# Attention prepared for two heads at once, mask rows by transfer, and gate logits made where heads are turned back

## The diff under test

Similarities, the choice of centroids and the mask rows are made for two heads at once. The raw q and k of a pair of heads are loaded once more, one head in each half of the partitions, and multiplied by a block of centroids that is zero where head and centroids don't belong together. The one-hot rows of both heads and of q and k are laid 32 apart, so that six transposes serve a pair; one ScalarE pass with a scale and a bias for each partition makes all mask rows, and transfers carry them to where the scores read them. Turning back is now a product with a block that has two unit matrices (which adds the halves) and the head's eight columns of the gate weights (which gives its share of the logits). GpSimd adds these shares up; the gating stage is gone, rows of x are stored head by head, and GpSimd makes the first expert's weight chunks, all eight before it adds the last head's logits.

```diff
 def similarities(pp, tiles):                     # TensorE
-    raw = q_raw if t < QT else k_raw
-    last = pe.matmul(sims[:, t * C:(t + 1) * C], raw[0:D, slot, (t % QT) * P:(t % QT + 1) * P], cT, start=True, stop=True)
+    raw = (q_pair, k_pair)[t % 2]
+    last = pe.matmul(sims[:, t * 2 * C:(t + 1) * 2 * C], raw[:, t // 2 * P:(t // 2 + 1) * P], cT, start=True, stop=True)
 def hot_transposes(pp):
-    for t in range(2 * QT):
-        rows = slice(0, C) if t < QT else slice(32, 32 + C)
-        last = pe.transpose(hot_T[rows, (t % QT) * P:(t % QT + 1) * P], one_hot[:, t, :], ident_bf[:, :])
+    for t in range(QT):
+        last = pe.transpose(hot_T[:, t * P:(t + 1) * P], one_hot[:, 4 * t:4 * t + 4, :].rearrange("p a c -> p (a c)"), ident_bf[:, :])
-def transpose_back(g, half):
-    for j in range(GT):
-        last = pe.transpose(bank[:, 6, j * P:(j + 1) * P], o_T[:, j * P:(j + 1) * P], ident[:, :])
+def turn_back(g, half):
+    w = back_w[:, bass.ds(g, 1), :].rearrange("p g w -> p (g w)")      # 64 + 8 columns
+    for j in range(GT):
+        last = pe.matmul(x_ps[:, j, :], o_T[:, j * P:(j + 1) * P], w, start=True, stop=True)
 def score(pp, g, n, slot, qt):
     for lo, hi in ((0, 512), (512, S)):
-        pe.matmul(ps[:, lo:hi], q_hi[0:K, slot, cols], k_hi[0:K, slot, lo:hi], start=True, stop=False)
+        pe.matmul(ps[:, lo:hi], q_hh[:, slot, at], k_hl[:, slot, lo:hi], start=True, stop=False)
+    if qt == 0:
+        pe.wait_ge(s_qlm, g + 1)
+        pe.wait_ge(s_khm, g + 1)
+        pe.wait_ge(s_mask[slot], (pp + 1) * 32)
     for lo, hi in ((0, 512), (512, S)):
-        last = pe.matmul(ps[:, lo:hi], q_lh[:, slot, cols], k_hl[:, slot, lo:hi], start=False, stop=True)
+        last = pe.matmul(ps[:, lo:hi], q_lm[0:D + C, slot, at], k_hm[0:D + C, slot, lo:hi], start=False, stop=True)
-def gate_logits(i):
...
-for t in range(T):                               # 48 transposes, 12 products, 12 transposes back
-    for k in range(DK):
-        last = pe.transpose(gT_ps[t % 2][:, k * P:(k + 1) * P], x_tiles[:, t, k * P:(k + 1) * P], ident[:, :])
...

-def split_q(g, turn, slot):                      # ScalarE
-    act.activation(q_hi[0:D, slot], q_raw[0:D, slot], ACT.Copy).then_inc(s_qhi, 1)
-def mask_rows(g, slot):
-    act.activation(q_hi[D:D + C, slot], hot_T[0:C, 0:S], ACT.Copy).then_inc(s_mask, 1)
+def make_mask_rows(pp):
+    act.activation(hot_rows[:, :], hot_T, ACT.Identity, scale=mask_line[:, 0:1], bias=mask_line[:, 1:2]).then_inc(s_hotr, 1)

-def mask_rows(g, slot):                          # VectorE
-    dve.tensor_scalar(k_hi[D:D + C, slot], hot_T[32:32 + C, 0:S], MASKED, -MASKED, ALU.mult, ALU.add).then_inc(s_kmask, 1)
-def sum_head(g, half):
-    dve.tensor_reduce(o_sum[:, :, :], o_ps, AX_X, ALU.add).then_inc(s_osum, 1)
-def store_head(g, half):
-    dve.tensor_tensor(x_tok[:, tiles, bass.ds(g, 1), :].rearrange("p q g d -> p q (g d)"), o_sum[:, :, :],
-                      row_inv[:, tiles].unsqueeze(2).to_broadcast([P, GT, D]), ALU.mult).then_inc(s_x, 1)
+def scale_x(g, stored, slot, half):
+    dve.tensor_tensor(x_head[:, slot, tiles, :], x_ps, row_inv[:, tiles].unsqueeze(2).to_broadcast([P, GT, XW]), ALU.mult).then_inc(s_x, 1)

+def add_logits(g, slot):                         # GpSimd
+    pool.tensor_tensor(logits[:, tiles, :], logits[:, tiles, :], x_head[:, slot, :, D:XW], ALU.add).then_inc(s_logit, 1)
+for c in range(C1):                              # after the last split_v
+    first_expert(pool, c)                        # one multiplication by 1 and one subtraction of 128x1024
+add_logits(G - 2, 0)
+for c in range(C1, HELD):
+    first_expert(pool, c)
+add_logits(G - 1, 1)

+def mask(g, pp, slot):                           # SyncE's transfers
+    sp.wait_ge(s_hotr, pp + 1)
+    for m, at in ((q_lm, 32 * slot), (k_hm, 64 + 32 * slot)):
+        sp.dma_start(m[D:D + C, slot, :].bitcast(F32), hot_rows[at:at + C, :]).then_inc(s_mask[slot], 16)
...
 for c in range(STAGES):
     load_chunk(c, w1_v[c, :, 0])
-sp.wait_ge(s_x, 2 * H)
-store_rows(0, 0, QT)
...
+store_head(G - 3, 1)
+store_head(G - 2, 0)
 for c in range(C1):
     load_chunk(C1 + c, w2_v[c, :, 0])
+store_rows(G - 1, 1, 0, GT, 2 * G - 1)
+store_rows(G - 1, 1, GT, QT, 2 * G)
```

More of the change, by code:

```diff
@@ L77, in attention_moe_gate @@
         before_e = sb("before_e", [P, E, E], F32)
-        wg_sb = sb("wg_sb", [P, DK, E], F32)
+        logits = sb("logits", [P, T, E], F32)
         gate = sb("gate", [P, T], F32)
@@ L120, in attention_moe_gate @@
         x2T_b = sb("x2T_b", [P, 2, DK, 4 * P], F32R)
+        att = ExitStack()
+        sb("first_expert_weights", [P, HELD, 2, CH], F32R, att)
+        c_minus = sb("c_minus", [P, 4 * QT, C], F32, att)
+        cen_rows = sb("cen_rows", [P, 2, D], F32, att)
+        cen_sq = sb("cen_sq", [P, D], F32, att)
+        cen_n = sb("cen_n", [P, 8], F32, att)
+        cen_pair = sb("cen_pair", [P, PAIRS, 2, C], F32, att)
+        mask_line = sb("mask_line", [P, 2], F32, att)
+        back_w = sb("back_w", [P, G, XW], F32, att)
+        q_pair = sb("q_pair", [P, S], F32, att)
+        k_pair = sb("k_pair", [P, S], F32, att)
+        q_raw = sb("q_raw", [P, 2, S], F32, att)
+        k_raw = sb("k_raw", [P, 2, S], F32, att)
+        v_raw = sb("v_raw", [P, 2, QT, D], F32, att)
+        v_split = sb("v_split", [P, 2, QT, 2, D], F32R, att)
+        q_hh = sb("q_hh", [P, 2, S], F32R, att)
+        k_hl = sb("k_hl", [P, 2, S], F32R, att)
+        q_lm = sb("q_lm", [P, 2, S], F32R, att)
+        k_hm = sb("k_hm", [P, 2, S], F32R, att)
+        hot_rows = sb("hot_rows", [P, S], F32, att)
+        probs = sb("probs", [P, 2, S], F32, att)
+        o_T = sb("o_T", [P, HALF], F32, att)
+        x_head = sb("x_head", [P, 2, QT, XW], F32, att)
+        neg_max = sb("neg_max", [P, 2], F32, att)
+        row_sum = sb("row_sum", [P, 2, QT], F32, att)
+        row_eps = sb("row_eps", [P, QT], F32, att)
+        row_inv = sb("row_inv", [P, QT], F32, att)
+        sim_max = sb("sim_max", [P, 4 * QT], F32, att)
+        sim_is_max = sb("sim_is_max", [P, 4 * QT, C], F32, att)
+        sim_idx = sb("sim_idx", [P, 4 * QT, C], F32, att)
+        first_idx = sb("first_idx", [P, 4 * QT], F32, att)
+        one_hot = sb("one_hot", [P, 4 * QT, 2 * C], BF16, att)
+        pT_hi = sb("pT_hi", [P, 2, QT, HALF], F32R, att)
+        pT_lo = sb("pT_lo", [P, 2, QT, HALF], F32R, att)
+        att.close()
+        moe = ExitStack()
+        w_split = sb("w_split", [P, 2 * HELD, 2, CH], F32R, moe)
         tiles_scope = ExitStack()
@@ L200, in attention_moe_gate @@
         x2T_raw = sb("x2T_raw", [P, DM], F32, moe)
+        routing = ExitStack()
+        r_tmp = sb("r_tmp", [P, TILES * E], F32, routing)
+        r_tmp2 = sb("r_tmp2", [P, E * TILES], F32, routing)
+        lane_hot = sb("lane_hot", [P, T, P], BF16, routing)
+        place_hot = sb("place_hot", [P, T, T], F32, routing)
+        place_values = sb("place_values", [P, T, VALUES, T], BF16, routing)
+        row_hot = sb("row_hot", [P, T, P], BF16, routing)
+        tile_hot = sb("tile_hot", [P, T, TILES], F32, routing)
+        tile_tokens = sb("tile_tokens", [P, T, 2, TILES], BF16, routing)
+        routing.close()
         x2T_a = sb("x2T_a", [P, 2, DK, 4 * P], F32R, moe)
@@ L208, in attention_moe_gate @@
         oT_ps = bank[:, 6, 0:HALF]
[L209 to L215, removed]
+        x_ps = bank[:, 6, 0:GT * XW].rearrange("p (j w) -> p j w", w=XW)
+        sims = bank[:, 7, 0:4 * QT * C]
+        hot_T = bank[:, 7, :].bitcast(BF16)[:, 0:S]
         rank = bank[:, 6, 0:T * E].rearrange("p (t e) -> p t e", e=E)
@@ L239, in attention_moe_gate @@
         s_cTs = sem("cen_T_ready")
[L240 to L244, removed]
+        s_pair = sem("pair_landed")
+        s_back_w = sem("gate_weights_landed")
+        s_qs = sem("q_scaled")
+        s_qhh = sem("q_high_done")
+        s_khi = sem("k_high_done")
+        s_khl = sem("k_low_done")
+        s_khm = sem("k_high_copied")
+        s_qlm = sem("q_low_done")
         s_sims = sem("sims_done")
@@ L251, in attention_moe_gate @@
         s_hotT = sem("one_hot_transposed")
-        s_mask = sem("q_mask_rows_done")
-        s_kmask = sem("k_mask_rows_done")
+        s_hotr = sem("mask_rows_made")
+        s_line = sem("mask_scale_and_bias_ready")
+        s_mask = [sem(f"mask_rows_landed{i}") for i in range(2)]
+        s_logit = sem("head_logits_added")
         s_S = sem("scores_done")
@@ L270, in attention_moe_gate @@
         s_out = [sem(f"out_written{i}") for i in range(2)]
[L271 to L277, removed]
+        s_rows = [sem(f"x_rows_written{i}") for i in range(2)]
         s_gx = sem("gate_exponent_ready")
@@ L330, in over_pairs @@
         def over_pairs(eng, body):
[L331 to L335, removed]
+            body(0)
+            with eng.Fori(1, PAIRS - 1) as pp:
+                body(pp)
+            body(PAIRS - 1)
         UNITS = 3 * FB
@@ L424, in load_v, with reload_pair @@
```

(172 more changed lines are left out.)

275 lines of the change are left out of this document (97 added, 178 removed).

## What the kernel has to compute

```python
# 1. clustered attention, for each of 16 heads
q_assign = argmax(einsum('bhsd,hcd->bhsc', q_n, c_n))      # q_n, k_n, c_n: rows of unit length
k_assign = argmax(einsum('bhsd,hcd->bhsc', k_n, c_n))
mask = q_assign[:, :, :, None] == k_assign[:, :, None, :]
scores = where(mask, scale * q @ k.T, -1e9)
attn = exp(scores - max(scores));  attn = attn / (sum(attn) + 1e-9)
x = (attn @ v) as (1536 tokens, 512)
# 2. one expert of eight for each token
logits = x @ w_gate                                        # (1536, 8)
expert_idx = argmax(logits);  gate_w = softmax(logits)[expert_idx]
x = gate_w * (maximum(x @ w1[e], 0) @ w2[e])               # e = expert_idx
# 3.
out = ((x @ w_a) * (x @ w_b)) @ w_out
```

## Where the time went without the edit

| what | value |
|---|---|
| median of 3 runs | 918.76 us (918.16 to 919.44) |
| the profiled execution's own time | 918.43 us |
| its span in the trace | 916.7 us |
| TensorE (PE) busy | 861.0 us, 94% |
| VectorE (DVE) busy | 526.4 us, 57% |
| ScalarE (ACT) busy | 384.8 us, 42% |
| GpSimd (POOL) busy | 323.2 us, 35% |
| PE in the chain that ended last | 71% |
| DVE in that chain | 20% |
| granted TensorE clock, mean | 0.986 of full speed |

### One profiled run, no edit

How to read it: one execution, slowest core, us unless ns; L and a number is a source line. 1 busy time by engine, 2 the same in 40 slices (tenths; PEclk the granted TensorE clock), 3 DMA queues, 4 the chain that set the end, 5 groups by cost and what they waited for, 6 DMA issues and landing times.

```text
span 916.7 us, 14116 instructions
## 1 busy us (share of the span) xinstructions
PE 861.0 (94%) x4633; PEld 705.9 (77%) x4634; DVE 526.4 (57%) x799; ACT 384.8 (42%) x752; POOL 323.2 (35%) x257
## 2 busy tenths in 40 slices
PE   4999999999999973989999999999999999999995
PEld 3788778887788731878888888878888888888884
DVE  3788998899988857999977760055211112211111
ACT  2676767667676742333434345421221212221111
POOL 7764566546664001535544455410000100010001
PEclk9999999999999996999999999999999999999998
DMA  5113211131114042587766673041000100010001
GB/s 122 44 45 75 54 43 43 49 80 43 43 44 168 1 161 65 208 263 249 243 221 211 211 234 93 27 134 46 12 24 11 47 1 24 1 46 0 1 1 46
DMA packets 34101, 78.68 MB, mean 86 GB/s; under 512 B 4304, under 2 KB 6352, under 8 KB 34064
## 3 DMA queue, kind: packets, MB, share of 16 engines
q1 hardware_dynamic: 27888, 61.93, 22.5%
q0 software_dynamic: 3440, 11.27, 3.8%
q10 hardware_dynamic: 2736, 4.98, 1.4%
HBM read 66.90 MB, written 11.27 MB: 85 GB/s over the span
## 4 chain that ended last, share of the span: by engine, by line
PE 71%; DVE 20%; issue 6%; DVEq 1%; ACT 1%; DMA 0%; SPq 0%; POOL 0%
PE bank L1263 17%; PE bank L1265 17%; PE bank L1264 17%; DVE pT_lo L887 5%; PE bank L1125 5%; DVE neg_max L919 5%; PE bank L1161 3%; DVE w_split L374 2%; PE bank L1300 2%; PE bank L1175 2%; PE bank L1177 1%; PE bank L1149 1%; DVE w_split L370 1%; PE bank L1224 1%; PE bank L1151 1%
## 5 line engine op out<-in xcount | busy, mean ns | idle before, releaser
L1098 DVE TENSOR_TENSOR ab_raw<-bank,a_sb 128x512 f32<-128x512 f32 x36 | 24.9, 692 | 191.3 <-PE bank L1265 191.3
L374 DVE TENSOR_TENSOR w_split<-stage,w_split 128x1024 fp32r<-128x1024 f32 x80 | 116.6, 1459 | 3.9 <-ACT w_split L368 1.3
L370 DVE CAST w_split<-stage 128x1024 fp32r<-128x1024 f32 x72 | 64.5, 896 | 74.9 <-PE bank L1265 74.4
L919 DVE TENSOR_REDUCE neg_max<-bank 128x1 f32<-128x768 f32 x96 | 91.3, 951 | 23.3 <-PE bank L1151 22.7
L668 ACT ACTIVATE pT_hi<-bank 128x384 fp32r<-128x384 f32 x192 | 84.9, 487 | 46.3 <-PE bank L1161 45.3
L686 ACT ACTIVATE probs<-bank,neg_max 128x768 f32<-128x768 f32 x96 | 86.6, 902 | 41.6 <-DVE neg_max L919 41.5
L887 DVE TENSOR_TENSOR pT_lo<-bank,pT_hi 128x384 fp32r<-128x384 f32 x192 | 97.6, 549 | 3.3 <-ACT pT_hi L668 2.3
L1161 PE MATMUL bank<-ident,probs 128*128 128x128 f32 x576 | 85.8, 282 | 4.7 <-DVE pT_lo L887 4.7
L585 POOL TENSOR_TENSOR hT_lo<-hT_raw,hT_hi 128x512 fp32r<-128x512 f32 x38 | 55.3, 1456 | 90.2 <-ACT hT_raw L738 89.6
L1161 PEld LDWEIGHTS bank<-ident,probs 128*128 128x128 f32 x576 | 65.1, 142 | 22.3 <-DVE pT_lo L887 16.5
L798 ACT ACTIVATE a_sb<-bank 128x512 f32<-128x512 f32 x36 | 21.5, 598 | 136.1 <-PE bank L1265 136.1
(11 more groups left out here) (224 smaller groups left out, 1858.7 us busy)
## 6 DMA issues: line engine op xcount, KB each, us to landing
stage<-w SPq DMA_DIRECT2D x64, 512.0 KB
q_raw<-qT SPq DMA_DIRECT2D x32, 192.0 KB, 3.5
k_raw<-kT SPq DMA_DIRECT2D x32, 192.0 KB, 3.7
sorted_y<-y_sb ACTq DMA_DIRECT2D x19, 256.0 KB, 4.2
v_raw<-v_keys SPq DMA_DIRECT2D x16, 192.0 KB, 3.6
stage<-w_a SPq DMA_DIRECT2D x6, 512.0 KB
stage<-w_b SPq DMA_DIRECT2D x6, 512.0 KB
stage<-w_out SPq DMA_DIRECT2D x6, 512.0 KB
```

Of the source, the lines that this page charges most:

```text
L370: eng.tensor_copy(dst[:, 0], src).then_inc(s_cvh, 1)
L374: eng.tensor_tensor(dst[:, 1], stage[:, i % STAGES], dst[:, 0].bitcast(F32), ALU.subtract).then_inc(s_cv, 1)
L919: dve.tensor_reduce(neg_max[:, qt % 2:qt % 2 + 1], scores[qt % 2][:, 0:S], AX_X, ALU.max, negate=True).then_inc(s_max, 1)
```

## On the chip

Run time went down by 3.0%.

The changed kernel takes 890.85 us (889.36 to 891.59), the kernel before beside it 918.57 us. The ratio is 0.9695, with a 95% interval of 0.9678 to 0.9712: about 28 us faster. Of the page after, these lines answer to the table of before; the last two give, in 40 slices of the span, PE's busy tenths and the clock granted to it.

The account below looks back on a forecast made before the run. The prediction took attention to be bound by TensorE and the expert stage to be full on PE. Its terms, 19 - 3 + 10 + 2 = 28 us faster, gave 890.5 us, between 878 and 904.

Parts of the forecast that it names:

- 27 + 6 - 13: TensorE's terms in attention: 27 us saved on similarities, 6 us on one-hot transposes, 13 us more for turning back.
- Attention is bound by TensorE, what VectorE loses only keeps it out of the way: Attention's steady part: PE busy 232.8 of 240 us, DVE 213.2, so PE's savings count almost fully.
- Net about 19 us less: Attention loop: TensorE's savings less its added work shorten it by about 19 us.
- The 27 us saved on similarities: Attention: 384 similarity instructions of 0.14 us become 192, saving about 27 us.
- The one-hot transposes: Attention: 192 transposes at 0.05 us become 48 wider ones of perhaps 0.08 us, saving 6 us.
- Turning back: Attention: 96 transposes of 0.17 us become float32 products, two instructions each at 0.15 us apiece, costing 13 us more.
- The little idle time stays: Attention: PE's small idle time is unchanged, leaving about 19 us net saving.
- The start gets about 3 us longer: Start: first scores wait for additional loads, a wider choice of centroids and two mask-row transfers; about 3 us more.
- GpSimd's last four chunks end some 11 us after the last head, which gives back 10 of 21 us: After the last head: late-loaded chunks hold the last logits some 11 us, saving 10 of 21.4 us.
- The two subtractions after the routing go as well, 2.4 us: After the routing: two DVE subtractions disappear, saving 2.4 us.
- Full on PE, and moves forward by the same sum: Expert stage: PE is full there, so the stage only moves forward by the summed 28 us.
- The rival that GpSimd's eight chunks would all start after the last head: After attention: 37 us of chunks take 16 us more than the gating stage; 938 us total; slower given 0.03.

## Review

### Why the prediction was right, and where its terms were not

The main cause of the measured outcome is that both engines which held the attention loop, TensorE and VectorE, have less to do in it. The loop over the heads got 17.1 us shorter, of 27.8 us of span. It would have been about 40 us with one small VectorE operation placed a block later; 22 to 23 us were lost because TensorE waited once in each pair of heads and ran at its lower clock after it. 9.8 us more come from the stretch where the gating stage was, and 4.5 us from the expert stage.

The forecast of 890.5 us met the measured 890.85, but its largest term, 19 us from the loop, did so by luck. It gave nothing for VectorE's relief, it took TensorE's saving too large, and it missed the lost 22 us; the errors cancel. (Its own terms, 27 + 6 - 13, make 20 and not 19.)

**"Attention is bound by TensorE, what VectorE loses only keeps it out of the way": wrong.** The loop was held by both. With TensorE's similarity products halved and spread evenly over the blocks, and nothing else, the loop of the kernel before went from 294.0 to 278.2 us; with VectorE's two operations that add and scale the halves made into one that reads TensorE's result, and TensorE's instructions as they were, it went to 281.2 us; with both, to 260.8 us. A busy share of 97% said that PE was seldom without an instruction, not that it ran them as closely as it could: with VectorE relieved it was busy 219.9 us of 220 and not 213.5, and took 1,555 instructions in them and not 1,482. What the step missed are two signs in the trace of before: 30% of the chain between 65 and 305 us was VectorE's maxima and low parts, and VectorE was itself busy 89%.

**"Net about 19 us less" on TensorE: too much.** The 27 us saved on similarities were the mis-sized term: an instruction with 32 columns takes 0.17 to 0.18 us where one with 16 took 0.14, so 192 of them save about 17 us of busy time (384 x 0.133 - 192 x 0.18; the products of k had taken 0.126). The one-hot transposes (0.09 us each against 0.08 estimated) were sized rightly. Turning back took 0.15 us an instruction, as estimated, but part of that is the lower clock: with the clock up it is 0.14 us (19.9 us for 144). So TensorE's own saving is about 10 us in the changed kernel (17 + 6 - 13) and 13 us where the clock stays up (17 + 6 - 10), and not 19.

**"The little idle time stays": wrong, and this cancels the rest.** Once in each pair of heads a one-hot of 1.46 us and row_eps of 1.43 us now stand in one block of queries on VectorE; each is held up until the GpSimd operation beside it ends. TensorE then waits 1.6 us, and its clock is granted at 1.2 and not 2.4 GHz for some 5 us on average. Over the loop that is a mean clock of 0.93 in 253 us, where it was 1.00. Moving row_eps one block later, and nothing else, took the waits and the fall of the clock away and gave 21.8 us (869.07 us); moving the one-hot and what follows it gave 22.6 us (868.23 us). So the change was worth about 40 us in the loop (294.0 to 254), and 22 to 23 of them were lost again at one place. In the kernel before, half the similarity products and the lighter scaling together gave 33.2 us; what gave the other 7 us no run separates. That both the wait and the fall of the clock belong to that block is shown by the runs; why VectorE waits for GpSimd is read from the traces. The Trainium skill (SBUF — State Buffer, section "SBUF: two separate sides") says that VectorE and GpSimd share one pair of ports as an exclusive lock, which one instruction holds to its end; of VectorE's operations it names those with two inputs in SBUF and those in a mode that uses both ports. The traces agree: the one-hot of 384 columns took 1.46 us beside GpSimd's 1.47 us, where another operation of that shape took 0.55 us, while pT_lo, which reads one input from TensorE's result in PSUM, kept its 0.55 us. And with three of GpSimd's weight chunks put beside the routing, the scaling l_sum, 12 columns wide, took 2.14 us and not 0.17.

**"The start gets about 3 us longer": too much.** It was 1.0 us. The mask rows' transfer is there, 2.16 us in the chain of waits and 0.6 us to issue, but the similarities begin at 7.2 us and not 9.2, as they no longer wait for GpSimd to scale q.

**"GpSimd's last four chunks end some 11 us after the last head, which gives back 10 of 21 us": right in size.** The stretch went from 21.0 to 11.2 us, and the chain in it is GpSimd's chunks (1.9 + 2.4 us each, against 2.0 + 2.6 forecast) and one addition of 0.25 us. The reason given, that the last four chunks are loaded late, wasn't what held them: their loads were issued from 301.9 us on, 12 us before the last head was scaled, as forecast, but GpSimd went through all eight chunks from 290 to 324.6 us and never waited for a load. With the last logits added after the fifth chunk they came 0.4 us after the last scaling, which shows that the chunks were the whole stretch. The kernel hardly gained by it, though (888.54 us against 890.85, their runs overlapping): the routing on VectorE then took 18 us and not 9, beside the same GpSimd work. Just ahead of this stretch 2.2 us were lost, which the prediction didn't have: TensorE waits 2.7 us for the last head's scaling (x_head), where it waited 1.7 us for its addition (o_sum), and its clock then stands at 0.50 to 0.69 for some 4 us (308 to 312 us), where it stayed at 1.00 before.

**"The two subtractions after the routing go as well, 2.4 us": right in kind, wrong in place.** Up to the first expert product the time grew by 0.5 us, because that product waits for gathered rows and not for those subtractions. But VectorE then began the second expert's weights earlier (3.8 us after the first expert product and not 5.7 us), and TensorE's wait of 2.8 us for them was gone, with the lower clock after it (0.87 in the 10 us over that wait): the rest of the kernel took 545.9 us and not 550.4. This is read from the two traces; no run took the two subtractions away alone, and the wait was also gone in the run with half the similarity products, which kept them but sent other tokens to the experts.

**"Full on PE, and moves forward by the same sum": right**, but for those 4.5 us. The rival that GpSimd's eight chunks would all start after the last head (938 us) didn't come: four ran beside the last two heads.

### What to carry to other kernels

A loop in which two engines are busy 97% and 89% can be held by both, as this one was: size a change by the chain, not by the busier engine, and test whether relief of either counts. When work is batched for fewer, longer steps, look at what stands behind what in one step of the loop on the engine that does it, because here one clump that made TensorE wait for 1.6 us also cost it its clock; moving one small operation by one step won 21.8 us, where the whole change had won 28. And before giving GpSimd elementwise work, ask which VectorE operations run beside it: some are lengthened to the end of GpSimd's instruction, however small they are (0.17 to 2.14 us for one of 12 columns), while reductions and operations that read PSUM kept their length here.

### What the runs showed of the hardware that was not expected

- A single wait of 1.6 us in TensorE's stream, once in 35 us, was followed by a granted clock of 0.50 for 5 us on average, in each of seven pairs; with waits of at most 0.4 us (both repaired kernels, from 45 us on) the clock stayed at 1.00 through the loop. The length of the wait alone doesn't settle it: the kernel before waits 1.7 us for the last o_sum (PE busy 0.82 of the 2 us from 322 to 324), and its clock stays at 1.00 for 20 us more.
- VectorE's row_eps (128x6) took 0.16 us or 1.4 us and more, depending on GpSimd; l_sum (128x12) took 0.17 or 2.14 us. Reductions beside the same GpSimd work kept their length (0.25 us for l_fst, 0.95 us for neg_max), and so did operations with one input in PSUM (0.55 us for pT_lo, 0.38 us for x_head). The kernel before had the same thing about once in a head: x_tok took 1.60 us beside GpSimd's 1.47 us (at 153.6 us of its span), and 0.35 us alone (at 145.7 us).
- Small float32 products of TensorE cost 0.13 to 0.14 us an instruction with 16 columns, 0.17 to 0.18 with 32 (0.18 in the changed kernel and in the one with the one-hot a block later alike, 13.0 us for 72), and 0.14 with 72 where the clock stays up (19.9 us for 144 in the kernel with the one-hot one block later). The cost didn't follow the number of columns, and no run here tells why.
